# Attention and two MLPs on one core: tiles 0 and 1 of the first MLP plain for four f pairs, as a tile pair for the other four

## What was changed

Tiles 0 and 1 are computed plainly for the first four f pairs only. The other four f pairs of both are computed as super 0, with seven products, adding into the same output banks. The sums of `a @ w_in1` are made in two halves, those of f pairs 4 to 7 first. `x_plain` holds the parts of tile 0 and half of tile 1, and `x_plain_parts_12` the other half. GpSimd rebuilds the raw first tile from its parts, makes the raw sums of the first half, and makes three low parts of `w_out1`. The row copies of tiles 0 and 1 move behind super 0. The diff, cut to its core:

```diff
-SLOTS_WEIGHTS = (1, 2, 3)
+SLOTS_WEIGHTS = (0, 2, 3)
+PLAIN_PAIRS = 4
...
-        SUPERS = [Super(u) for u in range(1, NU)]
+        SUPERS = [Super(u) for u in range(NU)]
...
-        for n in range(len(SUPERS) * PAIRS):
+        for n in range(PLAIN_PAIRS, NU * PAIRS):
...
# GpSimd
+            pool.wait_ge(v_lo, CB)
+            pool.tensor_tensor(by_c(v_t[:, 0, :, :, :]), in_blocks(x_plain[:, 0:CB, 0, :].bitcast(F32)),
+                               in_blocks(x_plain[:, 0:CB, 1, :].bitcast(F32)), ALU.add).then_inc(x_raw0, 1)
+            pool.wait_ge(p_lo, CB * NWC)
+            for c in range(CB):
+                pool.tensor_tensor(aw_raw[c][:, 0:4, :], half_w(0, c, 0).bitcast(F32), half_w(1, c, 0).bitcast(F32),
+                                   ALU.add).then_inc(a_raw0, 1)
+            for i in range(OUT1 + len(AFTER_A_W), OUT1_END):
+                raw_piece, parts, _, _ = piece(i)
+                pool.wait_ge(w_hi, i + 1)
+                pool.tensor_tensor(parts[1], raw_piece, parts[0].bitcast(F32), ALU.subtract).then_inc(wo_split, 1)
...
# ScalarE, slot_one
+                if ph.tile == 0 and k == 1:
+                    vT_hi(1)
+                if ph.tile == 1:
                     if k == 0:
-                        a_sum_hi(SUM3)
+                        a_sums_hi(1, 0)
                     if k == 1:
-                        y_copy(0, 0)
-                        y_copy(0, 1)
+                        a_sums_hi(1, 1)
+                        differences_hi(SUPERS[0], 0)
                     if k == 2:
-                        a_sum_hi(SUM2)
+                        differences_hi(SUPERS[0], 1)
                     if k == 3:
-                        a_sum_hi(SUM4)
...
+                        a_sums_hi(0, 0)
...
# ScalarE, super_extras
+                if s.number == 0:
+                    if k == 4:
+                        a_sums_hi(0, 1)
+                    if k == 6:
+                        differences_hi(ahead, 0)
+                        differences_hi(ahead, 1)
+                    if k == 7:
+                        first_plain_hi(ahead)
+                        last_plain_hi(ahead)
...
# VectorE, slot_one (new order)
                 if ph.tile == 0:
+                    if k == 1:
+                        a_raw1(0)
+                    if k == 2:
+                        for c in range(CB):
                             vT_lo(1, c)
+                    if k == 3:
+                        a_sum_of(1, SUM2)
+                        a_sum_of(1, SUM4)
                 else:
                     if k == 0:
+                        differences(s, 0)
                     if k == 1:
+                        a_sums_lo(1, 0)
                     if k == 2:
+                        a_sums_lo(1, 1)
                     if k == 3:
+                        differences_lo(s, 0)
+                one_g(ph, k)
+                if ph.tile == 0:
+                    if k == 0:
+                        v_transpose(1)
+                    if k == 1:
+                        a_raw1(1)
+                    if k == 2:
+                        a_sum_of(1, SUM1)
+                        a_sum_of(1, SUM3)
+                    if k == 3:
+                        a_sum_of(0, SUM1)
+                        a_sum_of(0, SUM3)
+                else:
+                    if k == 0:
                         differences(s, 1)
                         differences(s, 2)
+                    if k == 1:
+                        a_sum_of(0, SUM2)
+                        a_sum_of(0, SUM4)
+                    if k == 2:
+                        v_transpose(2)
+                    if k == 3:
                         differences_lo(s, 1)
...
# VectorE, extras_mid and extras of super 0
+                    if k == 6:
+                        a_sums_lo(0, 1)
+                    if k == 7:
+                        differences_lo(SUPERS[1], 1)
...
+                    if k == 4:
+                        v_transpose(3)
+                        a_sums_lo(0, 0)
+                    if k == 5:
+                        differences(ahead, 0)
+                        differences(ahead, 1)
+                        differences(ahead, 2)
+                    if k == 6:
+                        differences_lo(ahead, 0)
+                    if k == 7:
+                        last_plain_lo(ahead)
...
# TensorE
             for ph in ONE:
-                for k in range(PAIRS):
+                for k in range(PLAIN_PAIRS):
...
             def fifth_product(p):
...
-                    pe.wait_ge(a_lo, 4)
-                if p.k == 0:
-                    pe.wait_ge(x_dlo, 2 * p.s.number)
+                    pe.wait_ge(a_lo, 2)
+                if p.k == p.s.ks[0]:
+                    pe.wait_ge(x_dlo, 2 * p.s.number + 2)
```

More of the change, by code:

```diff
@@ L294, in __init__ @@
                 self.g = self.n // BLK
-                self.first = (number - 1) * PAIRS
+                self.first = max(0, number * PAIRS - PLAIN_PAIRS)
+                self.ks = range(0 if number else PLAIN_PAIRS, PAIRS)
                 self.dif, self.dif_raw = x_dif[number % 2], x_dif_raw[number % 2]
-                self.makes_forms = number if number <= PAIRS // 2 else None
             def forms(self):
@@ L307, in __init__ @@
             def __init__(self, s, k, before):
-                self.s, self.k, self.j, self.n, self.before = s, k, s.first + k, s.n, before
+                self.s, self.k, self.j, self.n, self.before = s, k, s.number * PAIRS + k - PLAIN_PAIRS, s.n, before
                 self.gp = gp[self.j % 2]
@@ L326, in build @@
         pairs_before = lambda s: s.first
-        next_super = lambda s: SUPERS[s.number] if s.number < NU - 1 else None
+        next_super = lambda s: SUPERS[s.number + 1] if s.number < NU - 1 else None
         for u in range(NU):
@@ L353, in build @@
         by_block = lambda x: x.rearrange("p (b i) -> p b i", i=P)
-        unit = lambda ph, f: ph.tile * FB + f
-        one_pair = lambda ph, k: ph.tile * PAIRS + k
+        unit = lambda ph, f: ph.tile * 2 * PLAIN_PAIRS + f
+        one_pair = lambda ph, k: ph.tile * PLAIN_PAIRS + k
         raw_units = lambda ph, k: e_sb[:, k % 2, 0:2 * ph.n].rearrange("p (f n) -> p f n", f=2)
@@ L373, in build @@
         plain_w = lambda k, x, c, i: win1[:, k, x * 2 * C + c * C + i * P:x * 2 * C + c * C + (i + 1) * P]
+        x_of = lambda t, x, c: x_12[:, x, :] if t and c == 0 else x_plain[:, c + t, x, :]
+        sums_w = lambda w, x, h, m: w[:, 4 * h:4 * h + 4, N_PLAIN:N_PLAIN + 4 * 2 * P].rearrange(
+            "p k (m x i) -> p k m x i", m=4, x=2)[:, :, 2 * m:2 * m + 2, x, :]
         sum_w = lambda w, x, m: w[:, :, N_PLAIN + m * 2 * P + x * P:N_PLAIN + m * 2 * P + (x + 1) * P]
@@ L436, in y_ready @@
         def y_ready(eng, t, c):
[L438 to L443, removed]
+            if t % 2 == 0:
+                eng.wait_ge(z_y[0], t + c + 1)
             elif c == 0:
-                eng.wait_ge(z_y[1], t // 2)
+                eng.wait_ge(z_y[1], t // 2 + 1)
             else:
-                eng.wait_ge(z_down, PAIRS * (t // 2))
+                eng.wait_ge(z_down, PAIRS * (t // 2 + 1) - PLAIN_PAIRS)
         CHUNKS = [CHUNK] * (ROWS // CHUNK) + [ROWS % CHUNK] * (ROWS % CHUNK > 0)
@@ L630, in _ @@
             v_load(3)
-            spill(0)
             v_load(4)
-            for s in SUPERS[:-1]:
+            for s in SUPERS[1:-1]:
                 form_load(s)
                 t = 2 * s.number
-                if s.number > 1:
-                    spill(t - 2)
+                spill(t - 2)
                 v_load(t + 3, n_of_tile(t + 3))
@@ L854, in form_plain_hi @@
                 act.wait_ge(d_form, 16 * s.number)
[L855 to L858, removed]
+                act.wait_ge(z_h21, pairs_before(s))
                 act.activation(s.forms()[:, :, A12:A22 + 1, 0, :], form_stage[:, :, 1, :, :], ACT.Copy).then_inc(f_hi, 1)
@@ L870, in slot_one @@
             def slot_one(ph, k):
-                back = shifted(ph, k, 1, PAIRS)
+                back = shifted(ph, k, 1, PLAIN_PAIRS)
                 relu(ph, k, 0)
@@ L978, in super_extras @@
                 ahead = next_super(s)
-                if ahead:
+                if s.number == 0:
[7 more added lines that the diff above has]
+                        last_plain_hi(ahead)
+                elif ahead:
                     if k == 1:
@@ L995, in super_extras @@
                         first_x_hi(k - 5)
-                if s.number > 1 and k == 1:
+                if s.number and k == 1:
                     y_copy(2 * s.number - 2, 0)
@@ L1291, in form_sums @@
                 dve.wait_ge(d_form, 16 * s.number)
[L1292 to L1295, removed]
+                dve.wait_ge(z_h21, pairs_before(s))
                 a11, a21, a12, a22 = (form_stage[:, :, f, c, :] for f in range(2) for c in range(CB))
@@ L1391, in _ @@
+                    if k == 2:
+                        v_transpose(2)
+                    if k == 3:
```

(21 more changed lines are left out.)

169 lines of the change are left out of this document (58 added, 111 removed).

## The computation

```python
s = kn.transpose(0, 2, 1) @ qn / tau          # q, k normalised over the rows
a = softmax(s);  x = v @ a                    # 6016 x 256
h = x @ w_in1;   g = where(h > 0, h, exp(min(h, 0)) - 1);  x = g @ w_out1
h = x @ w_in2;   g = h * sigmoid(h);                       out = g @ w_out2
```

## Baseline

| what | before |
|---|---|
| time, median of three runs | 988.19 us (987.87 to 988.51) |
| the profiled execution: time, span | 987.76 us, 986.0 us |
| TensorE busy | 979.3 us, 99% |
| VectorE busy | 808.2 us, 82% |
| ScalarE busy | 722.7 us, 73% |
| GpSimd busy | 32.6 us, 3% |
| chain that ended last, TensorE's share | 98% |

### Its profile

How to read it: one execution, slowest core, us unless ns; L and a number is a source line. 1 busy time by engine, 2 the same in 40 slices (tenths; PEclk the granted TensorE clock), 3 DMA queues, 4 the chain that set the end, 5 groups by cost and what they waited for, 6 DMA issues and landing times.

```text
span 986.0 us, 13111 instructions
## 1 busy us (share of the span) xinstructions
PE 979.3 (99%) x4654; PEld 870.1 (88%) x4654; DVE 808.2 (82%) x883; ACT 722.7 (73%) x1040; POOL 32.6 (3%) x35
## 2 busy tenths in 40 slices
PE   9999999999999999999999999999999999999998
PEld 8888888888888888889998888888888888889997
DVE  7779789888888888888875777887887888888886
ACT  6787778888888798888985666566666666666664
POOL 6510000000000000000000000000000000000000
PEclk9999999999999999999999999999999999999999
DMA  9920310302302301203214424352443434334333
GB/s 353 343 42 1 65 30 13 118 22 44 118 22 44 115 19 43 96 1 114 58 51 152 140 75 129 104 153 81 150 109 120 146 81 158 113 96 134 113 102 91
DMA packets 137788, 97.54 MB, mean 99 GB/s; under 512 B 114048, under 2 KB 121216, under 8 KB 137728
## 3 DMA queue, kind: packets, MB, share of 16 engines
q1 hardware_dynamic: 137120, 96.26, 32.3%
q10 hardware_dynamic: 608, 0.49, 0.2%
HBM read 77.07 MB, written 19.66 MB: 98 GB/s over the span
## 4 chain that ended last, share of the span: by engine, by line
PE 98%; DVE 1%; ACT 1%; issue 0%; POOL 0%; DVEq 0%; POOLq 0%
PE banks L1640 31%; PE banks L1898 21%; PE banks L1826 20%; PE banks L1766 18%; PE banks L1748 4%; PE banks L1659 3%; PE banks L1931 0%; PE banks L1678 0%; DVE h_second_tile L1406 0%; PE banks L1938 0%; DVE early_q_norm L1159 0%; DVE small L1153 0%; ACT g_raw L965 0%; ACT g_parts L975 0%; PE banks L1693 0%
## 5 line engine op out<-in xcount | busy, mean ns | idle before, releaser
L1640 PE MATMUL banks<-x_parts,w_in_parts 128*128 128x512 f32 (+1 forms) x1152 | 275.2, 375 | 0.0
L1640 PEld LDWEIGHTS banks<-x_parts,w_in_parts 128*128 128x128 f32 x1152 | 215.7, 189 | 28.3 <-issue 0.7
L1898 PE MATMUL banks<-g_pair_parts,w_forms 128*128 128x512 f32 (+1 forms) x987 | 239.3, 375 | 0.0
L1826 PE MATMUL banks<-g_parts,w_out_parts 128*128 128x512 f32 (+1 forms) x960 | 228.2, 374 | 0.0
L1030 ACT ACTIVATE g_pair<-banks 128x512 f32<-128x512 f32 (+1 forms) x192 | 112.8, 588 | 128.6 <-PE banks L1640 121.7
L1898 PEld LDWEIGHTS banks<-g_pair_parts,w_forms 128*128 128x128 f32 x987 | 186.6, 189 | 22.1
L1826 PEld LDWEIGHTS banks<-g_parts,w_out_parts 128*128 128x128 f32 x960 | 181.5, 189 | 20.6
L1524 DVE TENSOR_TENSOR g_pair_parts<-g_forms,g_pair_parts 128x1024 fp32r<-128x1024 f32 (+1 forms) x96 | 115.1, 1200 | 24.9 <-ACT g_pair_parts L1039 24.7
L1766 PE MATMUL banks<-x_difference_parts,a_w_in 128*128 128x512 f32 (+1 forms) x480 | 127.4, 374 | 0.2
L1039 ACT ACTIVATE g_pair_parts<-g_forms 128x1024 fp32r<-128x1024 f32 (+1 forms) x96 | 99.5, 1037 | 34.0 <-PE banks L1898 33.4
L1511 DVE TENSOR_TENSOR g_forms<-g_pair 128x1024 f32<-128x1024 f32 (+1 forms) x48 | 57.7, 1202 | 56.2 <-ACT g_pair L1030 56.1
(11 more groups left out here) (134 smaller groups left out, 1132.2 us busy)
## 6 DMA issues: line engine op xcount, KB each, us to landing
w_forms<-w_forms SPq DMA_DIRECT2D x48, 896.0 KB, 4.6
w_forms<-w_out_forms SPq DMA_DIRECT2D x4, 1792.0 KB, 6.1
early_qk<-q SPq DMA_DIRECT2D x23, 256.0 KB, 7.6
early_qk<-k SPq DMA_DIRECT2D x22, 256.0 KB, 7.9
y_raw<-y_rows SPq DMA_DIRECT2D x10, 512.0 KB, 3.2
x_parts<-y_raw SPq DMA_DIRECT2D x40, 128.0 KB, 4.7
out<-out_tile SPq DMA_DIRECT2D x40, 128.0 KB, 2.7
v_in<-v SPq DMA_DIRECT2D x36, 128.0 KB, 3.3
```

What stands on the lines that cost most here:

```text
L1640: mm = pe.matmul(dst, lhsT, rhs, start=first and n == 0, stop=last and n == len(todo) - 1)
L1826: mm = pe.matmul(y_bank(a, c)[:, 0:p.n], wout1[:, 2 * p.k + i, x, c * P:(c + 1) * P], by_turns(p.gp[:, y, h, 0:p.n]), start=first_of_bank, ...
L1898: mm = pe.matmul(m_banks[m][:, 0:u.n], ring[k % N_RING][:, form, x, :], by_turns(gp2[k % 2][:, y, operand, 0:u.n]), start=k == 0 and part ...
```

## Timing with the edit

New time over old: 1.0105, so slower.

| | before | after |
|---|---|---|
| time, median | 988.44 us (five runs) | 998.39 us (998.07 to 1000.16) |
| ratio to before | | 1.0105, 95% interval 1.0091 to 1.0120 |
| the profiled execution: time, span | 987.76, 986.0 us | 998.28, 996.3 us |
| TensorE busy | 979.3 us | 980.1 us |
| VectorE busy | 808.2 us | 823.8 us |

A forecast was written before the change was run, and what follows sets the result against it. TensorE was taken to bound the kernel: -2.6 + 1.9 + 0.6 + 0.2, about +0.1 us, less half a microsecond for overlap, gave 987.8 us, no measurable change (chance 0.64); range 985.7 to 989.8 us.

The forecast's parts named there:

- The saving: Four f pairs of tiles 0 and 1 go from plain to seven products: 12 fewer TensorE matmuls, 2.6 us less.
- That the plain tiles would hold: Plain tiles, preparation in eight slots instead of sixteen: 4.6 us of VectorE against 5.18 us of TensorE per slot, perhaps 0.2 us lost.
- That GpSimd's work ends well before it is read: The work moved to GpSimd was to finish well before its results are read; no cost was put on it.
- The wait at the hand-over: Fifth product, first pair after the plain tiles: second low part of the differences ends near 138.2 us, TensorE stops some 1.9 us.
- The pairs behind the hand-over: One more VectorE operation of 1.1 us in the first pair delays the sum freeing the fourth product: 0.5 to 0.8 us.
- half a microsecond for an overlap of the stall with the hand-over's small gaps: Where plain tiles end: some of the stall overlaps small gaps already there, giving half a microsecond back.
- The strongest way to the other side: Both low parts of the differences come in time, ScalarE and VectorE having caught up: about 985.9 us; chance of faster 0.24.

## Afterwards

### Why the prediction was wrong

The main cause of the loss is that the five operations moved to GpSimd, which read two SBUF tiles each, keep VectorE's operations with both inputs in SBUF from starting. With GpSimd only writing zeros to the same places, what it computes left out, the kernel took 990.8 us where the change takes 998.4 us and the old kernel 988.6 us. The second cause is the order of VectorE's work where the plain tiles end and the first tile pair begins (the hand-over): with that mended too, 988.5 us.

- **The saving was right.** Twelve matmuls of 0.216 us are 2.6 us. The kernel with GpSimd's reads taken out and the order at the hand-over mended ran 10 us faster than the changed one, but only level with the old one (988.5 us): the saving is eaten by the first three f pairs behind the hand-over, of which the first two took 1.1 us and the third 1.2 us longer than in the old kernel.

- **That the plain tiles would hold was the step that failed.** The prediction allowed 0.2 us there, since a slot (one f pair of one plain tile) holds 4.6 us of VectorE work against 5.18 us of TensorE's. The 4.6 us came from lengths that the old trace shows while GpSimd is idle (its last operation ends at 52.1 us there). In the changed kernel four VectorE operations on the plain tiles took 1.99, 3.39, 2.12 and 2.74 us where 1.22, 1.22, 0.68 and 0.68 us are usual, 6.4 us more in all, TensorE stopped four times, and this stretch became 5.0 us longer. Each of them started under a GpSimd operation and ended about its usual time after that one. Over eight slots 6.4 us are 0.8 us each, which by the prediction's own figure makes 5.4 us of VectorE time for 5.18 us of TensorE's (an estimate). With GpSimd writing zeros for 2.97 us in place of 2.35 us of reading, the same operations kept their usual lengths, and the kernel took 991.2 us. With only three of GpSimd's operations moved into the old kernel the same stretching showed (1.22 us became 1.58, 2.07 and 1.78 us) at no cost in time (988.5 us). So it is the reading, in both schedules, and what it costs is set by VectorE's room. The Trainium skill, page "SBUF — State Buffer", section "Who interferes with whom", states this: a VectorE instruction with two SBUF inputs contends with a GpSimd instruction that reads SBUF, not with one that only writes, and the one that is issued first goes to its end while the other is blocked. The traces agree on each point, with the numbers above; an operation with one input in the banks kept 1.22 us beside GpSimd's, and GpSimd too waited, 3.36 us for 2.35 us, where a VectorE operation stood ahead of it.

- **That GpSimd's work ends well before it is read was true and beside the point.** No wait of TensorE on GpSimd appeared on the plain tiles. An engine off the path was judged by its results alone, and not by what it keeps waiting while it makes them. Moving the five operations took 5 x 1.13 = 5.7 us off VectorE and gave it 6.4 us of waiting; with all five put back on VectorE the kernel took 997.6 us, not clearly apart from the change's 998.4 us.

- **The wait at the hand-over was found, but too small.** The forecast had TensorE stop 1.9 us at the fifth product, for the low part of the differences that now stands behind the last g of the plain tiles. It measured 3.6 us, and 2.2 us without GpSimd's reads: the mechanism and its size were right, the other 1.4 us are VectorE's delay from the plain tiles. With the change's order mended alone, both low parts ahead of the last g, the wait was 1.3 us and the kernel took 995.0 us.

- **A term was missing.** About 0.3 us after the end of the 3.6 us stop the granted clock fell to 0.50, the 1.2 GHz level, and the first nine matmuls took 3.66 us, most of them 0.43 us each in place of 0.22 us: 1.7 us more. With the stop filled by matmuls whose results nobody reads, the clock stayed at full and the kernel took 996.9 us, 1.5 us less. The Trainium skill, page "TensorE: Matmul & The Clock Gate", section "What's actually happening", says that an array that has stood idle runs at 1.2 GHz; this trace agrees. Behind stops of 2.2 and 1.3 us in other kernels here the clock did not fall, and in one execution not behind 3.9 us either.

- **The pairs behind the hand-over** had 0.6 us in the forecast, at the fourth product of the second pair, which VectorE's sum frees. They cost 0.6 us in the first two, the fifth product's wait and the clock apart, and 1.2 us in the third, which the forecast did not have and where VectorE makes the next differences. The wait that grew was that of the second pair's third product on ScalarE, 0.9 us in place of 0.25 us, not the fourth's. In the kernel with GpSimd's writes and the mended order it was 1.1 us; with the low part of one half of the sums moved ahead of the first pair's g as well, it fell to 0.25 us, but the second product's grew from 0.3 to 0.6 us.

- **0.7 us** of the difference between the two profiles lies before the change acts, and varies as much between profiles of other kernels here.

The sum as forecast was -2.6 + 0.2 + 1.9 + 0.6, about zero, less half a microsecond for an overlap of the stall with the hand-over's small gaps. No row stood behind that half microsecond, and the gaps did not shrink: the old kernel's waits of 0.3 and 0.25 us in these pairs measured 0.3 and 0.9 us. As measured the sum is -2.6 + 5.0 + 3.6 + 1.7 + 1.8 + 0.7 = 10.2 us. The strongest way to the other side that was named, everything in time and 985.9 us, looked in the wrong direction: the case with the large price, VectorE's lengths not holding, was not among those named.

What stays open: how the remaining waits of the first three pairs split between the amount of work and its places. With six f pairs plain the time went from 991.7 to 989.3 us by moving operations alone, so places make a part; a version free of these waits was not found.

### What to carry to other kernels

Before work goes to GpSimd, look at what VectorE runs at that time: operations with both inputs in SBUF will stand behind each GpSimd operation that reads SBUF, so for an already full VectorE five moved operations of 1.13 us came back as 6.4 us of waiting. Operation lengths read from a trace hold only for the neighbours they had there. And where a schedule is squeezed in half, put what the next product on TensorE waits for ahead of the last operation of the old stage, and price a stop of several us on TensorE at more than its own length.

### What the hardware showed that I had not expected

- With GpSimd's operations cut into quarters, VectorE and GpSimd took turns by pieces: VectorE's 1.22 us became 1.75 us, its 0.68 us became 1.22 us, GpSimd's eight pieces took 9.3 us where two whole operations took 2 x 2.6 us. So finer pieces removed little of the waiting: with the hand-over mended as well the kernel took 993.7 us, against 995.0 us with whole operations. Two other operations were moved in it too, so how much of these 1.3 us the cutting gave is open.
- The clock's fall is not certain for one and the same length of stop: 3.6 us in the changed kernel had it, 3.9 us in the profiled execution with everything on VectorE did not.
